# A fused retention, routing and MLP kernel: 64x64 pieces for the state's product, and a new order of copies, slab loads and splits

## The diff under test

- The product of the state with q is made from eight matmuls of 64x64 (one head each) in place of four of 128x128 over a state with zero blocks. `state` has half the width, without its memset and the wait on it, and one copy out of PSUM in place of two.
- y of odd pairs of heads lies with its two heads swapped, in a PSUM bank of its own; the decay constants and the rows of `w_gate` are swapped to match (`w_gate` is loaded in three transfers in place of one), and ScalarE swaps the heads back as it copies the rows, in three copies in place of one.
- Rank sums move to the bank of the parts, with a wait of `route` on `rank_step`.
- 16 more unread products follow the first scores. The two unread ones before the last `route`, and the wait on the first slab's split in front of them, are gone.
- ScalarE issues the first two slab loads at tiles 7 and 9 in place of 5 and 7; their halves are copied at tiles 9, 10, 11 and after the last in place of 7, 8, 10, 11, and VectorE's parts of the split are later as well.
- The rows of the last two tiles are sent after the first gather has landed. The second block's slabs 1, 2 and 3 wait until its gather has landed.

```diff
-    put("odec", g[:, :, None] ** t[None, None, :] / np.sqrt(D))
+    put("odec", g_y[:, :, None] ** t[None, None, :] / np.sqrt(D))
...
-        ps_y = ps[:, 2, :].rearrange("p (r n) -> p r n", r=NP)
+        ps_y = ps[:, 2:4, 0:2 * P].rearrange("p i (r n) -> p i r n", r=2)
...
-        state = sb("state", [P, NP, P], F32)
+        state = sb("state", [P, NP, D], F32)
...
-            sp.dma_start(wg[:, :, :].rearrange("p k e -> p (k e)"), w_gate).then_inc(const_landed, 16)
+            sp.dma_start(wg_pairs[:, :, 0, :], gate[:, :, 0, :]).then_inc(const_landed, 16)
+            for lo in (0, D):
+                sp.dma_start(wg_pairs[lo:lo + D, :, 1, :], gate[D - lo:2 * D - lo, :, 1, :]).then_inc(const_landed, 16)
...
-                if t:
+                if t and t < NT - 1:
                     send_rows(t - 1)
...
-            send_rows(NT - 1)
             for r in range(2):
                 sp.wait_ge(slots_landed[r], 16)
+            send_rows(NT - 2)
             load_slab(2)
+            send_rows(NT - 1)
             load_slab(3)
...
                     sp.wait_ge(split_done, RING * i + j + 1)
+                    if isinstance(i, int) and j == 1:
+                        for r in range(2):
+                            sp.wait_ge(slots_landed[r], 32)
                     sp.dma_start(stage[:, j, :], slabs[ds((slab + j) * P, P), :]).then_inc(slab_landed[j], 16)
...
-                act.wait_ge(state_zero, 1)
-                for lo in (0, D):
-                    nc.scalar.activation(state[lo:lo + D, :, lo:lo + D], ps_state[lo:lo + D, :, :], ACT.Copy
-                                         ).then_inc(state_copied, 1)
+                nc.scalar.activation(state[:, :, :], ps_state, ACT.Copy).then_inc(state_copied, 1)
...
-                nc.scalar.activation(x_rows[:, i, :], ps_rows, ACT.Copy).then_inc(rows_copied, 1)
+                to = x_rows[:, i, :].rearrange("p (a i h d) -> p a i h d", i=2, h=2, d=D)
+                rows_ = ps_rows.rearrange("p (a i h d) -> p a i h d", i=2, h=2, d=D)
+                nc.scalar.activation(to[:, :, 0], rows_[:, :, 0], ACT.Copy)
+                nc.scalar.activation(to[:, :, 1, 0], rows_[:, :, 1, 1], ACT.Copy)
+                nc.scalar.activation(to[:, :, 1, 1], rows_[:, :, 1, 0], ACT.Copy).then_inc(rows_copied, 1)
...
-                if t in (5, 7):
-                    load_slab((5, 7).index(t))
+                if t in (7, 9):
+                    load_slab((7, 9).index(t))
...
-                if t in (7, 8, 10, 11):
+                if t in (9, 10, 11):
...
             copy_rows(NT - 1)
+            first_half(3)
...
-                if t in (8, 9, 10):
-                    split_first(t - 8)
+                if t == 10:
+                    split_first(0)
...
-            split_first(3)
-            choose(NT - 1)
-            split_first(4)
+            split_first(1)
+            split_first(2)
+            choose(NT - 1)
+            split_first(3)
...
-            for n in (5, 6, 7):
+            for n in (4, 5, 6, 7):
                 split_first(n)
...
-                pe.wait_ge(state_copied, 2 * with_state(t))
-                for r in range(NP):
-                    nc.tensor.matmul(ps_y[:, r, :], state[:, r, :], q_dec[t % 2][:, r, :],
-                                     start=r == 0, stop=False, skip_group_check=True)
+                pe.wait_ge(state_copied, with_state(t))
+                for r, hp, lo, hi in heads():
+                    nc.tensor.matmul(y_part(r, hp), state[lo:hi, r, :], q_dec[t % 2][lo:hi, r, :],
+                                     start=r < 2, stop=False, skip_group_check=True)
...
                 pe.wait_ge(xT_ready, t + 1)
+                if t:
+                    pe.wait_ge(rank_step, t)
...
                 scores(t)
+                if t == 0:
+                    unread(16)
...
-            pe.wait_ge(split_done, 1)
...
-            spin(2)
             route(NT - 1)
```

More of the change, by code:

```diff
@@ L65, in constants @@
     t = np.arange(P)
-    head = 2 * np.arange(NP)[None, :] + (np.arange(P) // D)[:, None]
-    g = gamma[head]
+    pairs, halves = np.arange(NP)[None, :], (np.arange(P) // D)[:, None]
+    g = gamma[2 * pairs + halves]
+    g_y = gamma[2 * pairs + (halves + pairs) % 2]
     def put(name, a):
@@ L127, in build @@
         ps_logits = ps[:, 6, P:P + E]
-        ps_rank = ps[:, 3, 0:E]
-        ps_count = ps[:, 3, E:2 * E]
+        ps_rank = ps[:, 6, P + E:P + 2 * E]
+        ps_count = ps[:, 3, 2 * P:2 * P + E]
         ps_first = ps[:, 7, 0:4].rearrange("p (r a) -> p r a", r=2)
@@ L244, in build @@
         ones_ready = sem("ones_ready")
-        state_zero = sem("state_zero")
         q_scaled = sem("q_scaled")
@@ L371, in _ @@
             sp.dma_start(cst[:, first:], consts[:, first:]).then_inc(const_landed, 16)
-            sp.dma_start(wg[:, :, :].rearrange("p k e -> p (k e)"), w_gate).then_inc(const_landed, 16)
+            gate = w_gate.rearrange("p (a i e) -> p a i e", i=2, e=COLS)
+            wg_pairs = wg[:, :, :].rearrange("p (a i) e -> p a i e", i=2)
+            sp.dma_start(wg_pairs[:, :, 0, :], gate[:, :, 0, :]).then_inc(const_landed, 16)
+            for lo in (0, D):
+                sp.dma_start(wg_pairs[lo:lo + D, :, 1, :], gate[D - lo:2 * D - lo, :, 1, :]).then_inc(const_landed, 16)
             sp.dma_start(cap_i[:, :], capacity).then_inc(const_landed, 16)
@@ L577, in clear, with first_half @@
                 nc.scalar.memzero(y_sorted[:, lo * BANK:hi * BANK]).then_inc(y_cleared, 1)
+            def first_half(n):
+                j, half = n // 2, slice(n % 2 * SLAB // 2, (n % 2 + 1) * SLAB // 2)
+                act.wait_ge(slab_landed[j], 16)
+                nc.scalar.activation(w_hi[:, j, half], stage[:, j, half], ACT.Copy).then_inc(first_hi, 1)
             clear(14, 16)
@@ L582, in _ @@
             scale_q(1)
-            act.wait_ge(const_landed, 48)
+            act.wait_ge(const_landed, 80)
             nc.scalar.activation(before[:, :], const("before"), ACT.Copy).then_inc(before_ready, 1)
@@ L593, in _ @@
                     scale_q(t + 1)
-                if t in (7, 8, 10, 11):
[L596 to L599, removed]
+                if t in (9, 10, 11):
+                    n = (9, 10, 11).index(t)
+                    first_half(n)
                 if t >= NT - 2:
@@ L741, in _ @@
                 dve.sem_inc(s_, 1)
-            nc.vector.memset(state[:, :, :], 0.0).then_inc(state_zero, 1)
             nc.vector.memset(ones[:, :], 1.0).then_inc(ones_ready, 1)
@@ L807, in keep_y @@
                 dve.wait_ge(y_ready, t + 1)
-                nc.vector.tensor_tensor(xT[:, :, :], ps_y, odec, ALU.mult).then_inc(xT_ready, 1)
+                nc.vector.tensor_tensor(xT[:, :, :].rearrange("p (a i) n -> p i a n", i=2), ps_y,
+                                        odec.rearrange("p (a i) n -> p i a n", i=2), ALU.mult).then_inc(xT_ready, 1)
             steps = [0]
@@ L821, in _ @@
                 if t == 0:
-                    dve.wait_ge(const_landed, 48)
+                    dve.wait_ge(const_landed, 80)
                     nc.vector.tensor_copy(cap_f[:, :], cap_i[:, :])
@@ L1068, in scores, with y_part @@
                 done.then_inc(scores_ready, 1)
+            def y_part(r, hp):
+                at = (hp + r) % 2 * D
+                return ps_y[at:at + D, r % 2, r // 2, :]
             def from_state(t):
-                pe.wait_ge(state_copied, 2 * with_state(t))
-                for r in range(NP):
-                    nc.tensor.matmul(ps_y[:, r, :], state[:, r, :], q_dec[t % 2][:, r, :],
-                                     start=r == 0, stop=False, skip_group_check=True)
+                pe.wait_ge(state_copied, with_state(t))
+                for r, hp, lo, hi in heads():
+                    nc.tensor.matmul(y_part(r, hp), state[lo:hi, r, :], q_dec[t % 2][lo:hi, r, :],
+                                     start=r < 2, stop=False, skip_group_check=True)
             def from_chunk(t):
@@ L1082, in from_chunk @@
                         pe.wait_ge(masked, 2 * t + r // 2 + 1)
-                    done = nc.tensor.matmul(ps_y[lo:hi, r, :], v_dec[t % 2][:, r * P + lo:r * P + hi],
-                                            attn[:, hp, r, :], start=chunk(t) == 0 and r == 0, stop=r == NP - 1,
+                    done = nc.tensor.matmul(y_part(r, hp), v_dec[t % 2][:, r * P + lo:r * P + hi],
+                                            attn[:, hp, r, :], start=chunk(t) == 0 and r < 2, stop=r >= 2,
                                             skip_group_check=True)
@@ L1099, in route @@
             def route(t):
-                pe.wait_ge(const_landed, 48)
+                pe.wait_ge(const_landed, 80)
                 pe.wait_ge(xT_ready, t + 1)
+                if t:
+                    pe.wait_ge(rank_step, t)
                 for r in range(NP):
@@ L1141, in _, with unread @@
             pe.wait_ge(ones_ready, 1)
-            for _ in range(32):
```

(11 more changed lines are left out.)

## What the kernel has to compute

```python
for t in range(S):                                   # B=2, H=8, S=768, D=64
    state = gamma[None, :, None, None] * state + np.einsum('bhd,bhe->bhde', k[:, :, t], v[:, :, t])
    y[:, :, t] = scale * np.einsum('bhd,bhde->bhe', q[:, :, t], state)
x = y.transpose(0, 2, 1, 3).reshape(B * S, H * D)    # 1536 x 512
expert_idx = np.argmax(x @ w_gate, axis=1)           # first `capacity` tokens of each expert are kept
h = np.maximum(np.einsum('ecd,edf->ecf', disp, w1), 0.0)
x = gate_w * np.einsum('ecf,efd->ecd', h, w2)        # w1: 8 x 512 x 1024; 0 for tokens that are not kept
h = np.maximum(x @ w_in, 0.0)
return h * h @ w_out                                 # w_in: 512 x 2048
```

## Baseline

| | before |
|---|---|
| time, median of 3 | 528.21 us (527.66 to 529.16) |
| profiled execution, its own time | 524.99 us |
| its span | 523.2 us |
| TensorE busy | 499.4 us (95%) |
| VectorE busy | 280.0 us (54%) |
| ScalarE busy | 267.2 us (51%) |
| GpSimd busy | 138.8 us (27%) |
| mean granted TensorE clock | 0.981 |
| moved by DMA | 81.80 MB, mean 156 GB/s |

### Its profile

One profiled execution on the slowest core, in us unless ns is written; L12 is line 12 of the kernel. 1 busy time (PEld: TensorE's weight loads), 2 busy tenths in 40 slices (PEclk: granted clock), 3 DMA queues, 4 the chain that ended last, 5 costly groups with the idle time before them and its releaser, 6 DMA issues.

```text
span 523.2 us, 8826 instructions
## 1 busy us (share of the span) xinstructions
PE 499.4 (95%) x3135; PEld 436.2 (83%) x3135; DVE 280.0 (54%) x522; ACT 267.2 (51%) x428; POOL 138.8 (27%) x123
## 2 busy tenths in 40 slices
PE   6999989799999999999999999999999999999993
PEld 6887868698999999999888888888888888888882
DVE  2676757868788688778562233444333236342111
ACT  3536757456767767577553443454433337333211
POOL 1433441011110110680142221352212235122212
PEclk8999989799999999999999999999999999999997
DMA  8999747555575674775652222226223223100002
GB/s 284 276 249 317 225 93 315 206 216 192 206 270 173 268 249 158 244 239 154 233 192 105 106 81 80 100 70 231 80 80 120 96 105 107 53 0 0 0 0 80
DMA packets 21750, 81.80 MB, mean 156 GB/s; under 512 B 7776, under 2 KB 8032, under 8 KB 14560
## 3 DMA queue, kind: packets, MB, share of 16 engines
q1 hardware_dynamic: 17408, 72.64, 40.8%
q0 software_dynamic: 4032, 6.78, 4.1%
q10 hardware_dynamic: 288, 2.10, 1.3%
HBM read 75.13 MB, written 6.36 MB: 156 GB/s over the span
## 4 chain that ended last, share of the span: by engine, by line
PE 79%; DMA 9%; DVE 3%; ACT 3%; issue 2%; POOL 1%; SPq 0%; POOLq 0%; DVEq 0%; ACTq 0%
PE ps L324 49%; PE ps L344 16%; PE ps L346 7%; DMA y_sorted<-tiles_in 6%; DMA slot_rows<-x_all,row_block 2%; PE ps L1083 1%; ACT w_hi L574 1%; PE ps L1066 1%; DMA slot_token<-token_i,slot_i 1%; PE ps L1074 1%; PE ps L1207 1%; DVE w_lo L752 1%; PE ps L1110 1%; PE ps L1093 1%; POOL out L531 1%
## 5 line engine op out<-in xcount | busy, mean ns | idle before, releaser
L324 PE MATMUL ps<-w_hi,h_split 128*128 128x512 f32 x384 | 125.1, 389 | 0.0
L752 DVE TENSOR_TENSOR w_lo<-stage,w_hi 128x2048 fp32r<-128x2048 f32 x46 | 104.7, 2288 | 33.8 <-ACT w_hi L574 33.8
L324 PE MATMUL ps<-x_split,w_hi 128*128 128x512 f32 x384 | 118.3, 389 | 0.7 <-DVE x_split L974 0.7
L526 POOL TENSOR_TENSOR square<-relu 128x512 f32<-128x512 f32 x48 | 64.1, 1336 | 190.3 <-ACT relu L719 190.0
L574 ACT ACTIVATE w_hi<-stage 128x2048 fp32r<-128x2048 f32 x54 | 102.2, 1907 | 11.8 <-PE ps L324 11.8
L1023 DVE TENSOR_TENSOR h_split<-square,h_split 128x512 fp32r<-128x512 f32 x48 | 33.2, 692 | 134.4 <-POOL square L526 134.4
L719 ACT ACTIVATE relu<-ps 128x512 f32<-128x512 f32 x48 | 28.6, 596 | 130.3 <-PE ps L324 130.3
L324 PEld LDWEIGHTS ps<-x_split,w_hi 128*128 128x128 f32 x384 | 72.0, 188 | 15.8 <-DVE x_split L974 1.0
L324 PEld LDWEIGHTS ps<-w_hi,h_split 128*128 128x128 f32 x384 | 72.1, 188 | 15.1
L344 PE MATMUL ps<-h_split,w_hi 128*128 128x440 f32 x256 | 83.1, 382 | 1.1 <-DVE w_lo L752 0.5
L344 PE MATMUL ps<-x_split,w_hi 128*128 128x440 f32 x256 | 79.5, 371 | 0.6 <-DVE x_split L865 0.6
(11 more groups left out here) (140 smaller groups left out, 518.9 us busy)
## 6 DMA issues: line engine op xcount, KB each, us to landing
stage<-slabs SPq DMA_DIRECT2D x54, 1024.0 KB, 4.8
y_sorted<-tiles_in SPq DMA_DIRECT2D x21, 512.0 KB, 8.8
x_all<-x_rows SPq DMA_DIRECT2D x12, 256.0 KB, 8.1
stage<-slabs ACTq DMA_DIRECT2D x2, 1024.0 KB, 11.6
y_sorted<-tiles_in SPq DMA_DIRECT2D x4, 256.0 KB, 7.0
cst<-consts SPq DMA_DIRECT2D x1, 549.0 KB, 6.6
slot_rows<-x_all,row_block POOLq DMA_INDIRECT x16
row_next<-slot_token SPq DMA_DIRECT2D x14, 0.5 KB, 2.5
```

The source lines that it names most:

```text
L324: done = nc.tensor.matmul(out_ap, w[a], x[b], start=first and n == 0, stop=last and n == 2)
L526: nc.gpsimd.tensor_tensor(square[:, f % 2, :], relu[:, f % 2, :], relu[:, f % 2, :], ALU.mult).then_inc(f_square, 1)
L752: nc.vector.tensor_tensor(w_lo[:, j, :], stage[:, j, :], w_hi[:, j, :].bitcast(F32), ALU.subtract).then_inc(split_done, 1)
```

## Forecast, written ahead of the run

TensorE was taken as hardly idle from 8 to 67 us, with input loads landing only just in time. Gains of 5.0, 1.5, 3.3 and 1.9 us summed to 11.7, less 0.5 made 11.2: 517.0 us, between 512.0 and 522.0.

## Measured

Run time stayed within half a per cent, up by 0.46%.

| | before | after |
|---|---|---|
| time, median of 20 runs each | 526.93 us | 528.40 us |
| ratio of after to before | | 1.0046, 95% interval 1.0028 to 1.0064 |
| profiled execution, its own time | 524.99 us | 527.82 us |
| its span | 523.2 us | 526.0 us |
| last y of the tiles done | 67.7 us | 68.8 us |

The change makes the kernel 0.46% slower; 517.0 us had been forecast. Three stretches make up the 2.8 us between the two spans: the tiles end 1.1 us later, the way from there to the first block is 4.0 us longer (11.9 and 15.8 us), and from the first block on the kernel is 2.3 us shorter (443.7 and 441.4 us). So the 1.1 us alone is no loss that is shown.

A forecast was written before the change was run, and what follows sets the result against it.

The forecast's parts named there:

- the tiles were to end 5.0 us earlier: Tile phase: 5.5 us saved by four 64x64 pieces running together, less 0.5 us for possibly delayed constants.
- was to be 1.5 us shorter: After the last tile: of 2.9 us of split wait and unread products, 1.5 counted, as gathered rows must also be awaited.
- was to be 4.7 us shorter: From the first block on: 3.3 us from a freed second gather, 1.9 us of clock, less 0.5 us for later slabs.
- The pieces would save 5.5 us in ten tiles: State's product in the tiles: four 64x64 pieces run together, about 0.55 us less in each of ten tiles.
- I expect these to keep up: Tile phase: slab loads two tiles later make room for the tile loads, so these keep up; no size of its own.
- The split wait and unread products counted as 1.5 us of gain: After the last tile: TensorE's split wait and two unread products take 2.9 us, of which 1.5 was counted as gain.
- Slabs of the second block held back until its gather has landed would free that gather, 3.3 us, and give back the low clock after it, 1.9 us, less 0.5 us: Second block: held slabs free its 9.78 us gather; without the gap the clock recovers; 0.5 us off for slabs starting later.
- 0.5 us off for the constants: First tile: gate weights in three transfers of small pieces may delay the constants it waits on; 0.5 us taken off.

## Review

### Why the prediction was wrong

The forecast was 517.0 us, 11 us below the kernel before; measured was 0.46% more than before (528.40 against 526.93 us). The main cause of the loss is the removal of TensorE's wait for the first slab's split and of the two unread products ahead of the last tile's routing. With all of the change but the pieces, the kernel took 1.0048 of before. With the changed kernel's slab loads put back at tiles 5 and 7 it took 1.0047 [1.0005, 1.0090], and with the wait and the products put back as well 0.9991 [0.9962, 1.0020]. The expected gains did not arrive, for reasons of their own. Three terms make up the miss, counted in the two traces: the tiles were to end 5.0 us earlier and ended 1.1 us later, the way from there (the last y, the tiles' last product) to the first block was to be 1.5 us shorter and was 4.0 us longer, and the rest was to be 4.7 us shorter and was 2.3 us shorter.

- **The pieces would save 5.5 us in ten tiles.** The mechanism held: four 64x64 pieces run at once, and the product takes 0.67 us in place of 1.14, 0.47 us less. An undisturbed tile takes 4.74 us in place of 5.13, so the gain is 0.39 us a tile against 0.55 forecast, some 3.9 us over ten tiles. The Trainium skill, TensorEngine Tiling (Array Packing), section Overview, lists 64x64 as four independent tiles, and the trace agrees.
- **"I expect these to keep up", said of the tile loads. This is the step that failed first.** The tiles ended at 68.8 us, not at 63; what was saved became waits (TensorE idle for 6.7 us between 8 and 66 us, 2.4 us in the kernel before) and a stretch at the low clock. The kernel with the pieces alone took 0.9983 of before [0.9946, 1.0019], no gain that can be measured. The trace of the kernel before already shows the DMA engines taken up. Its stretches read: length, busy time of TensorE, its weight loads, VectorE, ScalarE and GpSimd, granted clock, DMA share, GB/s.

```profile
30.00:40.00 10.00, 9.90 (x143) 8.34 (x143) 7.24 (x30) 3.78 (x11) 3.88 (x4) 1.00 1.00 248
40.00:50.00 10.00, 8.81 (x134) 7.27 (x129) 6.18 (x25) 5.93 (x17) 3.53 (x4) 1.00 1.01 333
50.00:60.00 10.00, 10.00 (x148) 8.41 (x147) 7.58 (x30) 6.47 (x17) 2.77 (x4) 1.00 0.99 280
```

  The DMA engines are taken up for 0.99 to 1.01 of the time, at only 248 to 333 GB/s. I took the slab loads for what crowded them; with 15/16 of those two loads left out the changed kernel's tiles still ended at 67.7 us. GpSimd's scatters of the tokens, 128 elements of 4 bytes each, are what a run points to. With them moved out of the tiles, the holes of 4 to 86 GB/s for several us vanished, the packets of 2 or 4 KB that took more than 0.8 us fell from 118 to 26, and the tiles ended at 64.8 us. With the row writes moved out in their place the holes stayed, 92 such packets were left and the tiles ended at 69.9 us. The end of the tiles rests on one trace each and varies by itself: two kernels alike up to there gave 69.4 and 72.6 us. No run shows whether the pieces gain time once the scatters are out of the way. The Trainium skill, DMA: Bandwidth & Descriptors, section Specifications, puts the smallest transfer at full rate at 512 bytes, with a read-modify-write below that; the 4-byte scatters lie below that size, and no run here varied it.
- **The split wait and unread products counted as 1.5 us of gain.** This term had the wrong sign. Behind them stood the gather of the first block's rows, which set the end. TensorE reached it early, waited 5.18 us (0.72 us before), and then did its next work at a granted clock of 0.50, the lower of the two levels (1.2 GHz): 6.8 us of products in place of about 3.6. The gather itself was issued 2.2 us later (69.65 us in place of 67.45): GpSimd did it behind the scaling of v, an input of the last tile, which began when v had landed, at 65.9 us in place of 63.7. From the last y to the first block it took 15.8 us against 11.9. With 72 unread products filling the wait the three groups of products took 1.11, 1.11 and 1.68 us, at the full clock, but the time came only to 1.0033 of before [1.0002, 1.0064], an interval that overlaps both that of the loss and that of its cure. And with 15/16 of the first two slabs left out of both kernels, the changed one kept the full clock and took no longer from the last y to the first block (10.4 against 11.7 us), yet stood at 0.9963 [0.9925, 1.0000] against 0.9911 [0.9868, 0.9954]. That taking out the wait and the two products together costs the time is shown; that they do it by the idle time and the clock behind it is argued, and stays open, as does which of the two does it.
- **Slabs of the second block held back until its gather has landed would free that gather, 3.3 us, and give back the low clock after it, 1.9 us, less 0.5 us.** The gather did fall from 9.8 to 5.4 us and TensorE no longer waited for it. But the held slab then landed late: TensorE waited 1.6 us at the second block and 1.3 us further on, the latter with a low clock behind it. From the first block to the end it came to 2.3 us less, not 4.7. The hold by itself is worth nothing that can be measured. The kernel with the pieces alone, its slabs not held, took 0.9983 of before [0.9946, 1.0019]. The one that differs from it only by held slabs, later row sends and the 16 more unread products took 0.9991 [0.9962, 1.0020]. In their traces the part from the first block on took 441.2 and 439.9 us, and in the first the second gather took 7.1 us without any hold.
- **0.5 us off for the constants.** Not seen: they landed at 11.2 us, before at 11.6. The second tile's v came later, and TensorE waited 0.4 us for it.
- **Not foreseen:** with its first slab load at tile 7, ScalarE's queue stood for 4.3 us at the issue, which held up the logits for 2.55 us. All six runs with the first slab load there show it (3.0 to 5.0 us), and none of the five with it at tile 5. It did not make the difference in time: without it the changed kernel stayed at 1.0047.

### What to carry to other kernels

When every load lands only just in time and the DMA engines read as taken up, a faster product on TensorE can turn into waits, as it did here; look first at what the engines are doing at low GB/s, and at the smallest transfers. Before taking out a wait or padding work, find the next wait behind it: if a transfer ends last there, the time goes to idling, and the work behind it may run at the low clock. A point in time that is read from one trace can lie 3 us off in the next, so a change of 1 us there needs timed runs beside it. A transfer held back for another's sake has to be followed to its own first reader.

### What the runs showed of the hardware

- Scatters of 128 elements of 4 bytes to memory go together with stretches of several us in which packets of 2 or 4 KB take 0.8 to 3.6 us each (the median is 0.16 us): 118 such packets in the changed kernel's tiles, 26 with the scatters moved out.
- A DMA share near 1.0 need not be a full rate. From 24 to 28 us the changed kernel's engines were taken up for 0.77 of the time and moved 39 GB/s; from 30 to 40 us it was 1.05 at 302 GB/s.
- TensorE, after 5.2 us without work, did the next 6.8 us of products at a granted clock of 0.50, that is at 1.2 GHz; with unread products in that wait it kept 1.00. In three other traces, after 4.5, 4.5 and 4.9 us without work, it fell to 0.50 as well.
- An issue of a DMA on ScalarE's queue took 3.0 to 5.0 us in six traces, in place of 0.36 to 0.39. It went with the first such load standing at tile 7 and not at tile 5, and not with its size: it took 3.8 us with the load cut to a sixteenth. Why was not settled.
